# Reordering the prologue of a fused recurrence and two-layer-pair kernel: halves of a scan, thirds of a turn, order of copies and sums

## The edit

The decays of unit 0 are loaded in two halves, the second from ScalarE's queue, and their running product is made in two scans. The state sums of unit 0 go to another bank, ahead of the scores of unit 1; those of unit 1 go behind its turn. The turn of unit 1 writes three banks, and its high and low parts are made in thirds, for each of which the first product of step 0 waits by itself. ScalarE splits weight tile 3 before it copies the outputs of unit 0; VectorE makes the first two activations before it splits weight tile 4, and sets the slopes earlier. Filler matmuls are moved, and their number goes from nine to five. The new semaphores' declarations are left out below.

```diff
--- before.py
+++ after.py
@@ -47,9 +47,9 @@
         for _stage, _lag in (("prod", 5), ("inv", 4), ("scale", 3), ("scores", 2), ("mix", 1), ("turn", 0)):
             PLAN.setdefault(_turn - _lag, []).append((_stage, _u))
 ORDER = ("turn", "scores", "prod", "inv", "scale", "mix")
-FIRST_PLAN = [("scores", 0), ("scores", 1), ("outputs", 0), ("sums", 0), ("outputs", 1), ("turn", 0), ("sums", 1), ("turn", 1)]
+FIRST_PLAN = [("scores", 0), ("sums", 0), ("scores", 1), ("outputs", 0), ("outputs", 1), ("turn", 0), ("turn", 1), ("sums", 1)]
 WARM = 24
-FILL = {("scores", 0): 5, ("turn", 1): 4}
+FILL = {("sums", 0): 4, ("sums", 1): 1}
 
 
 def plan_of(step):
...
@@ -238,6 +242,14 @@
         def turn_bank(u):
             return y_ps[2] if u == 1 else t_ps
 
+        def sums_bank(u):
+
+            return h_ps[1] if u == 0 else scores_bank(u, 1)
+
+        def turn_of_second(m):
+
+            return ((y_ps[2], a_ps[0], a_ps[1])[m])[:, 0:P]
+
         def out_tok(u):
             return y_all[:, 0].rearrange("p m t -> p (m t)") if u == 1 else o_tok[:]
 
@@ -282,7 +294,8 @@
                     wait_split_out(sp, i - RAW_SECOND)
                 sp.dma_start(raw_of(i), w[1, i - FT]).then_inc(raw2_loaded[(i - FT) % RAW_SECOND], 16)
 
-            load_alpha(0)
+            half = PAIRS // 2
+            sp.dma_start(by_pair(alpha_sb[0:ROWS, 0, 0:SCAN])[:, 0:half, 1:SEG], decays[0][:, 0:half]).then_inc(first_half_loaded, 16)
             load_qk(0)
             load_alpha(1)
             load_qk(1)
@@ -343,6 +356,7 @@
                                         w_hi[:, i, D_MODEL:].bitcast(F32), ALU.subtract).then_inc(w_lo_out_early, 1)
 
             def keep_last(u):
+                pool.wait_ge(first_half_done, 1)
                 pool.wait_ge(prod_done, u + 1)
 
                 ge(pool, state_done, 2 * states_before(u - 1) if u >= 2 else 0)
@@ -416,6 +430,11 @@
                 act.wait_ge(o_turned, u + 1)
 
                 ge(act, h_done, FT * (n - 1))
+                if u == 1:
+                    for m in range(KT):
+                        nc.scalar.activation(x_hi[:, 0, m, CHUNK:2 * CHUNK], turn_of_second(m),
+                                             ACT.Copy).then_inc(x_hi_done if m == KT - 1 else x_first_hi, 1)
+                    return
                 nc.scalar.activation(x_hi[:, n % 2, :, j * CHUNK:(j + 1) * CHUNK],
                                      turn_bank(u)[:, 0:D_MODEL].rearrange("p (m t) -> p m t", m=KT),
                                      ACT.Copy).then_inc(x_hi_done, 1)
@@ -457,16 +476,18 @@
                 nc.scalar.activation(y_of(n, m), y_ps[m][:, 0:width(n)].rearrange("p (c t) -> p c t", t=CHUNK),
                                      ACT.Copy).then_inc(y_copied[m], 1)
 
+            half = PAIRS // 2
+            act.dma_start(by_pair(alpha_sb[0:ROWS, 0, 0:SCAN])[:, half:, 1:SEG], decays[0][:, half:]).then_inc(alpha_loaded[0], 16)
             copy_k(0)
             split_w(0)
             split_w(1)
+            copy_k(1)
             split_w(2)
+            split_w(3)
             copy_outputs(0)
-            copy_k(1)
             copy_outputs(1)
             turn_hi(0)
             turn_hi(1)
-            split_w(3)
             split_w(4)
             for s in range(AHEAD):
                 relu_of(s)
@@ -511,15 +532,22 @@
 
             def running_product(u):
                 al = alpha_sb[0:ROWS, u % 2]
+                begin = 0
+                if u == 0:
+                    begin = SCAN // 2
+                    dve.wait_ge(first_half_loaded, 16)
+                    nc.vector.tensor_tensor_scan(prod[0:ROWS, 0:begin], al[:, 0:begin], starts[0:ROWS, 0:begin], 0.0,
+                                                 ALU.mult, ALU.add).then_inc(first_half_done, 1)
                 dve.wait_ge(alpha_loaded[u % 2], 16 * load_count(u))
 
                 ge(dve, q_scaled, u)
                 ge(dve, last_kept, u)
-                nc.vector.tensor_tensor_scan(prod[0:ROWS], al[:, 0:SCAN], starts[0:ROWS], 0.0,
+                nc.vector.tensor_tensor_scan(prod[0:ROWS, begin:], al[:, begin:SCAN], starts[0:ROWS, begin:], 0.0,
                                              ALU.mult, ALU.add).then_inc(prod_done, 1)
 
             def inverse(u):
                 al = alpha_sb[0:ROWS, u % 2]
+                dve.wait_ge(first_half_done, 1)
                 dve.wait_ge(prod_done, u + 1)
                 ge(dve, inv_done, u)
                 ge(dve, k_scaled, u)
@@ -555,7 +584,7 @@
                 heads = []
                 for e in range(2):
                     r, c = slice(ODD * e, ODD * e + HD), slice(HD * e, HD * (e + 1))
-                    sums = scores_bank(u, 1)[r, 0:PAIRS * 2 * HD].rearrange("p (h d) -> p h d", h=PAIRS)[:, :, c]
+                    sums = sums_bank(u)[r, 0:PAIRS * 2 * HD].rearrange("p (h d) -> p h d", h=PAIRS)[:, :, c]
                     heads.append((state[r, u % 2, :, c], sums, p_last[r, u % 2].unsqueeze(2).to_broadcast([HD, PAIRS, HD])))
                 if fresh(u):
                     for now, sums, last in heads:
@@ -570,6 +599,16 @@
             def turn_lo(u):
                 n = block_of(u)
                 j = u - STARTS[n]
+                if u == 1:
+                    for m in range(KT):
+                        if m < KT - 1:
+                            dve.wait_ge(x_first_hi, m + 1)
+                        else:
+                            dve.wait_ge(x_hi_done, 2)
+                        nc.vector.tensor_tensor(x_lo[:, 0, m, CHUNK:2 * CHUNK], turn_of_second(m),
+                                                x_hi[:, 0, m, CHUNK:2 * CHUNK].bitcast(F32),
+                                                ALU.subtract).then_inc(x_lo_done if m == KT - 1 else x_first_lo, 1)
+                    return
                 dve.wait_ge(x_hi_done, u + 1)
                 cols = slice(j * CHUNK, (j + 1) * CHUNK)
                 nc.vector.tensor_tensor(x_lo[:, n % 2, :, cols], turn_bank(u)[:, 0:D_MODEL].rearrange("p (m t) -> p m t", m=KT),
@@ -622,16 +661,16 @@
             dve.wait_ge(state_cleared, 1)
             mask(0)
             mask(1)
+            dve.wait_ge(slopes_loaded, 16)
+            nc.vector.tensor_scalar(slopes[:], slopes[:], -1.0, 1.0, ALU.mult, ALU.add).then_inc(slopes_set, 1)
             update_state(0)
             turn_lo(0)
             turn_lo(1)
             update_state(1)
-            dve.wait_ge(slopes_loaded, 16)
-            nc.vector.tensor_scalar(slopes[:], slopes[:], -1.0, 1.0, ALU.mult, ALU.add).then_inc(slopes_set, 1)
             dve.wait_ge(slopes_set, 1)
-            split_w(EARLY)
             for s in range(AHEAD):
                 activate(s)
+            split_w(EARLY)
 
             for n in range(BLOCKS):
                 for f in range(FT):
@@ -705,8 +744,9 @@
                 last.then_inc(outputs_done, 1)
 
             def sums_of(u):
-                vs, sums = v_of(u), scores_bank(u, 1)
+                vs, sums = v_of(u), sums_bank(u)
                 if keeps_state(u):
+                    pe.wait_ge(v_loaded[u % 2], 16 * load_count(u))
                     pe.wait_ge(k_tok_done, states_before(u) + 1)
                     for h in range(PAIRS):
                         for e in range(2):
@@ -722,7 +762,8 @@
                     pe.wait_ge(x_lo_done, u)
                 o = out_tok(u)
                 for m in range(KT):
-                    last = nc.tensor.transpose(turn_bank(u)[:, m * P:(m + 1) * P], o[:, m * P:(m + 1) * P], ident[:])
+                    to = turn_of_second(m) if u == 1 else turn_bank(u)[:, m * P:(m + 1) * P]
+                    last = nc.tensor.transpose(to, o[:, m * P:(m + 1) * P], ident[:])
                 last.then_inc(o_turned, 1)
 
             def attention(stage, u):
@@ -754,15 +795,25 @@
                     i = f if n == 0 else FT + f
                     pe.wait_ge(w_hi_done, i + 1)
                     wait_split_in(pe, i)
-                if f == 0 and n < N1:
+                if s == 0:
+                    pe.wait_ge(x_lo_done, 1)
+                elif f == 0 and n < N1:
                     pe.wait_ge(x_lo_done, STARTS[n] + SIZES[n])
                 elif f == 0:
                     pe.wait_ge(x2_lo_done, KT * (n - N1 + 1))
 
                 ge(pe, g_done, h_user_before(s) + 1)
-                terms = [(slice(k * P, (k + 1) * P), x_hi[:, n % 2, k, 0:w_], x_lo[:, n % 2, k, 0:w_], k == 0, k == KT - 1)
-                         for k in range(KT)]
-                three_products(h_bank(s)[:, 0:w_], f, terms).then_inc(h_done, 1)
+                if s == 1:
+                    pe.wait_ge(state_done, 2)
+                for k in range(KT):
+                    if s == 0 and k < KT - 1:
+                        pe.wait_ge(x_first_hi, k + 1)
+                        pe.wait_ge(x_first_lo, k + 1)
+                    elif s == 0:
+                        pe.wait_ge(x_lo_done, 2)
```

(7 more changed lines are left out.)

## The program it belongs to

```python
# attention, per batch and head: q, k, v, alpha are (4, 8, 768, 48)
for t in range(S):
    state = alpha[:, :, t, :, None] * state + einsum('bhd,bhe->bhde', k[:, :, t], v[:, :, t])
    y[:, :, t] = einsum('bhd,bhde->bhe', q[:, :, t], state)
x = y.transpose(0, 2, 1, 3).reshape(3072, 384)
# first pair of layers, w_in (384, 2048), w_out (2048, 384)
h = x @ w_in;  x = (maximum(h, 0) + alpha1 * minimum(h, 0)) @ w_out
# second pair, other weights; beta = 1
h = x @ w_in2; g = where(h >= 1, h, where(h <= -1, 0, (h + 1) ** 2 / 4)); out = g @ w_out2
```

## The kernel as it stood

| what | before |
|---|---|
| median time | 908.63 us |
| profiled execution: time, span | 908.45 us, 906.6 us |
| TensorE busy over the span | 897.6 us (99%) |
| TensorE busy from 18 to 22 us, from 22 to 24 us | 2.82 of 4, 1.59 of 2 us |
| TensorE busy from 32 to 40 us, from 40 to 60 us | 7.11 of 8, 19.22 of 20 us |
| VectorE busy from 28 to 60 us | 30.21 of 32 us |
| TensorE busy from 60 to 200 us | 140.00 of 140 us |
| granted TensorE clock, every stretch | 1.00 |

### Its profile

How to read it: one execution, slowest core, us unless ns; L and a number is a source line. 1 busy time by engine, 2 the same in 40 slices (tenths; PEclk the granted TensorE clock), 3 DMA queues, 4 the chain that set the end, 5 groups by cost and what they waited for, 6 DMA issues and landing times.

```text
span 906.6 us, 14263 instructions
## 1 busy us (share of the span) xinstructions
PE 897.6 (99%) x5754; PEld 755.4 (83%) x5754; DVE 445.6 (49%) x614; ACT 300.3 (33%) x561; POOL 301.8 (33%) x267
## 2 busy tenths in 40 slices
PE   8999999999999999999999999999999999999998
PEld 7999988888888888888888888888888888888886
DVE  7887665555566555564245633333333333333332
ACT  4543332223223222322345532332232332332222
POOL 4333232222323232232234343243343343252322
PEclk9999999999999999999999999999999999999999
DMA  9522211112111111110123100100100100100101
GB/s 302 164 60 78 73 51 40 40 44 66 40 40 45 46 41 40 40 30 8 62 70 104 36 1 1 35 1 0 35 1 1 35 1 1 36 1 0 35 1 35
DMA packets 31984, 39.44 MB, mean 44 GB/s; under 512 B 2096, under 2 KB 25136, under 8 KB 31920
## 3 DMA queue, kind: packets, MB, share of 16 engines
q1 hardware_dynamic: 31920, 38.55, 13.9%
HBM read 33.82 MB, written 4.72 MB: 43 GB/s over the span
## 4 chain that ended last, share of the span: by engine, by line
PE 96%; DVE 2%; issue 0%; ACT 0%; DVEq 0%
PE y_ps L745 14%; PE y_ps L747 14%; PE y_ps L746 14%; PE h_ps L745 11%; PE h_ps L747 10%; PE h_ps L746 10%; PE a_ps L746 3%; PE a_ps L747 3%; PE a_ps L745 3%; PE a_ps L682 3%; PE a_ps L703 2%; PE a_ps L696 2%; PE t_ps L746 1%; PE t_ps L747 1%; PE t_ps L745 1%; PE t_ps L725 1%
## 5 line engine op out<-in xcount | busy, mean ns | idle before, releaser
L355 POOL TENSOR_TENSOR g_lo<-g,g_hi 128x512 fp32r<-128x512 f32 (+1 forms) x208 | 254.9, 1226 | 586.1 <-ACT g_hi L443 586.1
L745 PE MATMUL y_ps<-g_lo,w_hi 128*128 128x512 f32 (+1 forms) x624 | 233.3, 374 | 0.5 <-POOL g_lo L355 0.5
L747 PE MATMUL y_ps<-g_hi,w_lo 128*128 128x512 f32 (+1 forms) x624 | 232.6, 373 | 0.0
L746 PE MATMUL y_ps<-g_hi,w_hi 128*128 128x512 f32 (+1 forms) x624 | 232.5, 373 | 0.0
L436 ACT ACTIVATE g<-h_ps 128x512 f32<-128x512 f32 (+1 forms) x151 | 83.4, 552 | 328.3 <-PE h_ps L747 323.5
L588 DVE SCALAR_TENSOR_TENSOR g<-g 128x512 f32<-128x512 f32 x96 | 66.4, 692 | 227.6 <-ACT g L436 227.6
L745 PE MATMUL h_ps<-x_lo,w_hi 128*128 128x512 f32 (+1 forms) x453 | 173.2, 382 | 1.6 <-ACT w_hi L396 1.6
L747 PE MATMUL h_ps<-x_hi,w_lo 128*128 128x512 f32 (+1 forms) x453 | 166.4, 367 | 0.0
L746 PE MATMUL h_ps<-x_hi,w_hi 128*128 128x512 f32 (+1 forms) x453 | 166.4, 367 | 0.0
L745 PEld LDWEIGHTS y_ps<-g_lo,w_hi 128*128 128x128 f32 x624 | 117.4, 188 | 22.0 <-issue 0.9
L746 PEld LDWEIGHTS y_ps<-g_hi,w_hi 128*128 128x128 f32 x624 | 117.4, 188 | 20.7
(11 more groups left out here) (85 smaller groups left out, 807.9 us busy)
## 6 DMA issues: line engine op xcount, KB each, us to landing
qk_sb<-qk SPq DMA_DIRECT2D x24, 448.0 KB, 4.1
y_all<-w SPq DMA_DIRECT2D x16, 384.0 KB, 8.3
alpha_sb<-decays SPq DMA_DIRECT2D x24, 224.0 KB, 3.1
v_sb<-v SPq DMA_DIRECT2D x24, 192.0 KB, 4.2
y<-y_all SPq DMA_DIRECT2D x18, 256.0 KB, 2.6
qk_sb<-w SPq DMA_DIRECT2D x8, 384.0 KB, 3.0
alpha_sb<-w SPq DMA_DIRECT2D x4, 384.0 KB, 3.4
att<-w SPq DMA_DIRECT2D x4, 384.0 KB, 3.3
```

The costliest lines, as they stand in the source:

```text
L355: nc.gpsimd.tensor_tensor(g_lo[:, s % G_RING, 0:w_], g32[:, s % G32_RING, 0:w_], g_hi[:, s % G_RING, 0:w_].bitcast(F32), ALU.subtract).the ...
L745: nc.tensor.matmul(out_, wh, lo, start=start, stop=False)
L746: nc.tensor.matmul(out_, wh, hi, start=False, stop=False)
L747: last = nc.tensor.matmul(out_, wl, hi, start=False, stop=stop)
```

## Measured

The edit hardly moved the run time (-0.13%).

The changed kernel took 907.26 us (median of 22 runs, 906.73 to 908.18), the kernel before 908.51 us beside it (22 runs, 908.12 to 909.13). The ratio is 0.9987, with a 95% interval from 0.9981 to 0.9993: faster by 1.25 us, or 0.14%, so inside the 0.2% that the prediction had given a chance of 0.53. The profiled execution took 906.97 us, with a span of 905.2 us against 906.6 us, and is one of the shorter ones: its gain of 1.4 to 1.5 us is a little above that of the medians.

What follows compares the result with a forecast made beforehand. TensorE is busy in every microsecond from 60 us, so the end moves only as its stream starts earlier; prologue terms of 0.4, 0.2 to 0.3, 0.9 and others, less 0.2 us, give about 1.75 us: 906.9 us, range 906.2 to 908.1 us.

Steps and rivals of the forecast that it cites:

- Thirds of the turn: Turn of unit 1: last third ready about 1.1 us after the start, three matmuls follow; some 0.9 us go.
- the low part of unit 0: In the prologue: it may still hold VectorE and give 0.2 us back.
- Halves of the scan: Scan of unit 0: if half its load lands sooner, its end and everything behind come 0.2 to 0.3 us earlier.
- Sums of unit 0 ahead: State sums of unit 0 leave the chain, where they took 0.36 us, and fill TensorE's wait on VectorE.
- Order behind the outputs: Behind unit 1's outputs only ScalarE's copy of them stands before unit 1's turn, 0.55 us with hand-overs: 0.4 us gained.
- Activations ahead of the split: Removes TensorE's wait before step 2, but step 0's second product hangs on ScalarE's high part: gains nothing more.
- The way to a slower kernel: ScalarE's half load behind its table load, then tile 3's split holding output copies: 909.5 us; only the first: about 907.8 us.

## Afterwards

### Why the prediction was right

The forecast was 906.9 us within 906.2 to 908.1 us, and the time was 907.26 us. **The main cause of the gain is that TensorE's stream of products starts earlier: the first product of step 0 at 17.29 instead of 18.81 us and the second at 22.21 instead of 23.68 us in the profiled executions, and nothing behind changes.** In 14 kernels (the two and twelve variants of them) the profiled time less the start of that second product was 884.67 to 885.01 us, 884.67 to 884.79 in all but one. That part of the reasoning, that only the prologue counts and that VectorE's nearly full stretch from 28 to 60 us shifts with it, stands as it was given. The sum of the terms, about 1.75 us, was 0.3 us above the 1.47 us of the trace and 0.5 us above the medians' 1.25 us. Its parts were less right than their sum: one term was twice too large, while one was too small and 0.2 us were taken off for nothing, which is luck.

The warming matmuls, idle ones at the start of TensorE's stream, ended at 8.80 us before and 8.76 us after in the two profiled executions, so these can be compared directly. The 1.52 us by which the first product moved are 0.43 us ahead of the scores of unit 1 (12.57 to 12.14 us), 0.36 us from there to the outputs of unit 1, 0.27 us from there to the turn of unit 1, and 0.46 us behind it.

- *Thirds of the turn, forecast 0.9 us: about 0.46 us.* The start of the first product moved by 0.46 us beyond that of the turn (1.52 against 1.06 us), and with the turn in one piece again the stretch from the end of the warming to the first product grew by 0.45 us. (The median of that kernel, 908.24 us, is 0.98 us over the changed one's; the trace of it accounts for half.) The step that failed is this term: it counted three matmuls behind the last third. The thirds came every 0.2 us, but three matmuls take 0.36 us, so TensorE does not wait for the last third: all nine matmuls, 1.1 us, stand behind the first, and what is saved is the high and low part of two thirds, (0.49 + 0.56) - (0.28 + 0.28) = 0.49 us. The 0.2 us that the low part of unit 0 was to take back did not show: the low part of the first third began 0.06 us behind the end of its high part.
- *Halves of the scan, forecast 0.2 to 0.3 us: 0.43 us ahead of the scores of unit 1, though VectorE gained 0.64 us.* The half landed 0.75 us sooner. The rest was hidden behind TensorE's own work, the warming above all, which the prediction had not in its sum. With one load and one scan the changed kernel's median grew by 0.46 us (0.28 us when each is set against the kernel before beside it), its shortest run by 0.53 us and its longest by 0.07 us, and in a traced execution whose warming ended late, at 10.13 us, nothing was lost; with 18 warming and 2 filler matmuls the halves were worth 0.75 us.
- *Sums of unit 0 ahead, forecast 0.36 us because they would fill a wait: 0.36 us against the kernel before, but nothing to be had twice.* They left the stretch between the outputs, and TensorE's wait of 0.39 us was gone. But the halves claimed the same wait. The chain of the changed kernel is TensorE's own work from 1.59 to 15.39 us, and with the sums and ScalarE's copy of k put back in it the turn of unit 1 came 7.22 instead of 7.18 us behind the warming; the median, 907.88 us, was still 0.62 us longer, which that trace does not explain. What the sums surely do is to free `k_tok`: with the sums alone put back, ScalarE's copy of k waited 3.38 us for them and the kernel took 909.74 us, slower than before the change. Early sums and ScalarE's early copy of k are one edit, not two.
- *Order behind the outputs, forecast 0.4 us: 0.27 us* (the turn of unit 1 moved by 1.06 us, the outputs ahead of it by 0.79 us).
- *Activations ahead of the split, forecast to gain nothing: right.* With the old order the kernel took 906.92 us, no longer than the changed one. The wait before the second product of step 0 hung on ScalarE, as was said: with the high part put ahead of relu of step 1 and of a weight split, that product started 1.16 us sooner and the kernel took 906.30 us.
- *The way to a slower kernel*, ScalarE's half load behind its table load of 1.28 us, did not happen: the load was issued at 0.80 us and the table load came after it, at 1.26 us. Nor did the split of tile 3 hold the output copies (the first had 0.16 us of idle time before it, and that was a wait for TensorE).

What the prediction missed altogether is that the change turns the start of the prologue from VectorE's chain into TensorE's. The kernel before had a wait of 0.39 us on VectorE in it; the traced execution of the changed kernel has none, so the uncertain end of the warming goes through to the end. Its runs spread over 1.45 us, those of the kernel before over 1.0 us, and with 18 and 2 instead of 24 and 4 matmuls over 0.21 us, at 906.72 us. The Trainium skill, page "TensorE: Matmul & The Clock Gate", section "Part 1: The HAM clock gate", says that the array starts slow and speeds up at a moment that differs from run to run, by 0.5 us to either side. The traces agree that the moment differs, but it differs by more: in the 14 profiled executions the pace of the idle matmuls doubled between 4.5 and 7.7 us, and the same 24 matmuls ended between 8.58 and 10.13 us.

### What to carry to other kernels

Ask of every saving in a prologue which engine's chain is in front there after the change, fillers and warming included: here 0.64 us saved on VectorE and 0.36 us saved on TensorE gave 0.79 us together, because both drew on one wait of 0.39 us. When an operation is cut in pieces to start its consumer sooner, only the first piece's time counts if the consumer takes longer for a piece than the producer. Size warming by the trace, with its spread from run to run in view: 24 warming and 4 filler matmuls in place of 18 and 2 cost up to 1.4 us in the changed kernel, while 18 and 2 cost the kernel before 1.4 us (909.98 against 908.57 us), with a clock that fell.

### What the runs showed of the hardware

- The starts of identical idle matmul records went from 0.21 us apart to 0.11 us apart at 4.9 us in one execution and at 7.7 us in another, a factor of two, as between the two levels of the clock, 1.2 and 2.4 GHz. The column of the granted clock shows 1.00 all along, but the trace's first record of that clock begins at this very step, so the column does not show the slow level at the start.
- An idle stretch of TensorE of 1.2 us, from 10.62 to 11.83 us, came ahead of a fall of the granted clock to 0.50 at about 14 us, which lasted 3.4 us and cost 1.5 us in the matmuls that it met. In the profiled execution of the changed kernel with 18 and 2 matmuls TensorE also stood idle for 1.2 us, from 10.1 to 11.27 us, and the clock stayed at 1.00; that kernel's 11 runs within 0.21 us say that it seldom or never fell. With one load and one scan besides, TensorE stood idle for as long, up to 12.07 us, and the clock stayed at 1.00 there too. Two things differ: between the warming and the idle stretch these two have the sums' 0.5 us of matmuls more, and their idle stretch began 5.0 and 5.6 us behind the rise of the clock (5.91 and 4.53 us), that of the kernel whose clock fell 3.5 us behind it (7.15 us). Which of them kept the clock up was not tried.
- A load of half the size, 112 instead of 224 KB, landed 0.6 to 1.2 us sooner than the whole, 0.85 us on average (scans starting at 3.26 to 3.60 us in ten profiled executions against 4.20 to 4.44 us in four), while its bytes at the 250 to 360 GB/s of that stretch would explain about 0.4 us, by estimate. The other half went out on a second queue at the same time; which of the two did it was not tried.
